# Attention scores by queries with the mask added on VectorE, and gate products in four column quarters

**Profiler page.** How to read it: one execution, slowest core, us unless ns; L and a number is a source line. 1 busy time by engine, 2 the same in 40 slices (tenths; PEclk the granted TensorE clock), 3 DMA queues, 4 the chain that set the end, 5 groups by cost and what they waited for, 6 DMA issues and landing times.

```text
span 1118.7 us, 19688 instructions
## 1 busy us (share of the span) xinstructions
PE 1061.4 (95%) x6382; PEld 880.2 (79%) x6384; DVE 705.1 (63%) x1146; ACT 523.6 (47%) x890; POOL 177.6 (16%) x202
## 2 busy tenths in 40 slices
PE   7999998249999999999988999999999999999998
PEld 4888887138888888888777888888888888888886
DVE  2454545874525122212229998888988888988986
ACT  1222222223433222222227667666667666766664
POOL 3122120561222221212133520000000000000000
PEclk9999999579999999999999999999999999999999
DMA  5676663427151111111240001001001000100101
GB/s 175 178 234 189 198 178 94 155 67 257 43 196 38 46 38 46 38 47 39 94 162 29 11 1 62 14 0 56 19 0 47 28 0 0 56 0 0 38 1 38
DMA packets 38783, 81.38 MB, mean 73 GB/s; under 512 B 8511, under 2 KB 9151, under 8 KB 38740
## 3 DMA queue, kind: packets, MB, share of 16 engines
q1 hardware_dynamic: 33476, 64.54, 18.0%
q0 software_dynamic: 5264, 16.26, 4.8%
HBM read 62.69 MB, written 19.40 MB: 73 GB/s over the span
## 4 chain that ended last, share of the span: by engine, by line
PE 90%; DVE 6%; DMA 2%; issue 1%; ACT 0%; POOL 0%; SPq 0%; DVEq 0%; POOLq 0%
PE ps L1494 8%; PE ps L1496 7%; PE ps L1495 7%; PE ps L1482 7%; PE ps L1481 7%; PE ps L1480 7%; PE ps L1407 4%; PE ps L1409 4%; PE ps L1408 4%; PE ps L1386 4%; PE ps L1388 4%; PE ps L1387 4%; PE ps L1291 4%; PE ps L1257 3%; PE ps L1265 2%; PE ps L1396 2%
## 5 line engine op out<-in xcount | busy, mean ns | idle before, releaser
L1494 PE MATMUL ps<-wout_hi,gT_hi 128*128 128x512 f32 x384 | 151.5, 394 | 2.1 <-DVE gT_lo L1172 2.1
L1496 PE MATMUL ps<-wout_hi,gT_lo 128*128 128x512 f32 x384 | 149.7, 390 | 0.0
L1495 PE MATMUL ps<-wout_lo,gT_hi 128*128 128x512 f32 x384 | 149.5, 389 | 0.0
L821 ACT ACTIVATE den<-ps 128x512 f32<-128x512 f32 x96 | 57.4, 598 | 158.9 <-PE ps L1482 158.9
L1480 PE MATMUL ps<-x2T_hi,win_hi 128*128 (+1 forms) x336 | 130.9, 390 | 0.9 <-DVE num L1151 0.9
L1482 PE MATMUL ps<-x2T_hi,win_lo 128*128 (+1 forms) x336 | 130.8, 389 | 0.0
L1481 PE MATMUL ps<-x2T_lo,win_hi 128*128 (+1 forms) x336 | 130.7, 389 | 0.0
L1145 DVE TENSOR_TENSOR num<-num,ps 128x512 f32<-128x512 f32 x96 | 65.8, 686 | 44.2 <-ACT num L822 44.0
L1045 DVE TENSOR_TENSOR xT_lo<-ps,xT_hi 128x512 fp32r<-128x512 f32 x27 | 18.7, 691 | 117.3 <-ACT xT_hi L759 117.3
L1407 PE MATMUL ps<-w_hi,hT_hi 128*128 x208 | 86.3, 415 | 1.3 <-DVE y_sb L1058 1.3
L766 ACT ACTIVATE hT_hi<-ps 128x512 fp32r<-128x512 f32 x52 | 30.9, 597 | 117.3 <-PE ps L1396 66.3
(11 more groups left out here) (196 smaller groups left out, 2198.4 us busy)
## 6 DMA issues: line engine op xcount, KB each, us to landing
w_raw<-moe_w SPq DMA_DIRECT2D x32, 512.0 KB, 6.0
qk_in<-qk SPq DMA_DIRECT2D x32, 448.0 KB, 4.2
v_in<-v SPq DMA_DIRECT2D x32, 260.0 KB, 3.2
x_rows<-x_sb SPq DMA_DIRECT2D x32, 192.0 KB, 2.1
out<-out_sb SPq DMA_DIRECT2D x24, 256.0 KB, 2.1
x_raw<-y_rows SPq DMA_DIRECT2D x22, 256.0 KB, 2.6
wout_raw<-moe_w_out SPq DMA_DIRECT2D x4, 1024.0 KB, 7.8
win_raw<-moe_w_in POOLq DMA_DIRECT2D x16, 224.0 KB, 4.1
```

The source lines that it names most:

```text
L1494: mm(bank, gT_hi[:, gs, tok], wout_hi[:, f, :], start=f == 0, stop=False, skip_group_check=True)
L1495: mm(bank, gT_hi[:, gs, tok], wout_lo[:, f, :], start=False, stop=False, skip_group_check=True)
L1496: last = mm(bank, gT_lo[:, gs, tok], wout_hi[:, f, :], start=False, stop=f == FD - 1, skip_group_check=True)
```

**Old kernel.**

- median of 3 runs: 1120.19 us
- the profiled execution: 1120.65 us, span 1118.7 us
- TensorE (PE) busy: 1061.4 us, 95%
- VectorE (DVE) busy: 705.1 us, 63%
- ScalarE (ACT) busy: 523.6 us, 47%
- GpSimd (POOL) busy: 177.6 us, 16%

**Task.**

```python
def _attn_ref(q, k, v, mem_k, mem_v):          # B, H, S, D = 4, 8, 768, 64
    chunk, left_ctx, right_ctx = (32, 16, 8)   # 8 memory keys
    scale = 1.0 / np.sqrt(D)
    for c in range(S // chunk):
        ...
        k_full = np.concatenate([mem_k, k_ctx], axis=2)
        v_full = np.concatenate([mem_v, v_ctx], axis=2)
        scores = scale * np.matmul(q_c, k_full.transpose(0, 1, 3, 2))
        scores = scores - np.max(scores, axis=-1, keepdims=True)
        a = np.exp(scores)
        a = a / (np.sum(a, axis=-1, keepdims=True) + 1e-09)
        out[:, :, c_start:c_end] = np.matmul(a, v_full)

def _moe_ref(x, modality_id, w_gate, modality_bias, w1, w2):  # x: 3072 x 512, 8 experts, F = 1024
    logits = x @ w_gate + modality_bias[modality_id]
    e_idx = np.argmax(logits, axis=1)
    ...                                        # softmax of the logits, gate_w = that of the chosen expert
        h = np.maximum(x[mask] @ w1[e], 0.0)
        out[mask] = gate_w[mask, None] * (h @ w2[e])

def _moe2_ref(x, w_in, w_out, a, b):           # 512 -> 2048 -> 512
    h = x @ w_in
    ...                                        # P: cubic in h; Q: 1 + |b0||h| + |b1|h^2
    return (P / (Q + 1e-06)) @ w_out
```

**Patch.** Scores are computed once, by queries. VectorE scales them and adds a mask read from SBUF, writes the result to SBUF and reduces it there; ScalarE takes the exp head by head with the maximum as its bias. TensorE transposes the probabilities, ScalarE copies them out of PSUM, and the product with v is as before. The gate's product is turned: the weights, padded to 32 columns, are the stationary operand, and each of the four pieces of the model dimension has its own 32 columns of the array; ScalarE copies the four partial sums along with the next block's transposed x, and one more product adds them. The selector matrices and GpSimd's clearing of their tile are gone. Each engine's order of work changes with this, and ahead of the first blocks stand 18 filling products where there were 12. The diff, without declarations:

```diff
-FILL = {-1: 6, 0: 6}
+FILL = {-1: 12, 0: 6}
 QK_SLOTS, V_SLOTS, X_SLOTS = 4, 4, 4
 KINDS = 3
...
-def selectors():
-
-    sel = np.zeros((AUG, KINDS, HEADS, KEYS), np.float32)
-    for at in range(HEADS):
-        sel[at, :, at, :] = 1
-        sel[HEADS + at, :, at, :] = 1
+def masks():
+
+    m = np.full((QB, KINDS, KEYS), NEG, np.float32)
+    m[:, :, :NMEM] = 0
     for kind, j in enumerate((0, 1, BPS - 1)):
         w = window_start(j)
         for c in range(CPB):
             first = j * QB + c * CHUNK
             lo, hi = max(0, first - LEFT), min(SEQ, first + CHUNK + RIGHT)
-            sel[2 * HEADS + c, kind, :, NMEM:] = NEG
-            sel[2 * HEADS + c, kind, :, NMEM + lo - w:NMEM + hi - w] = 0
-    small = np.zeros((P, 2 * QB), np.float32)
-    for c in range(CPB):
-        small[2 * HEADS + c, c * CHUNK:(c + 1) * CHUNK] = 1
-    small[:QB, QB:] = np.eye(QB)
-    return bf16_bits(sel.reshape(AUG, -1)), bf16_bits(small)
+            m[c * CHUNK:(c + 1) * CHUNK, kind, NMEM + lo - w:NMEM + hi - w] = 0
+    return m
 
 
...
         load_qk(0)
-        sp.dma_start(small[:, :], small_bits.bitcast(BF16)).then_inc(small_in_a, 16)
-        sp.wait_ge(sel_zero, 1)
-        sp.dma_start(sel[0:AUG, :, :, :].rearrange("p w h k -> p (w h k)"), sel_bits.bitcast(BF16)).then_inc(sel_in, 16)
+        sp.dma_start(mask[:, :, :], mask_rows).then_inc(mask_in, 16)
         load_qk(1)
         load_v(0)
         load_qk(2)
         sp.dma_start(ident[:, :], consts[:, 0:P]).then_inc(ident_in, 16)
-        sp.dma_start(wg[:, :, :], w_gate.rearrange("(c p) e -> p c e", p=P)).then_inc(wg_in, 16)
+        sp.dma_start(wg[:, :, :], w_gate).then_inc(wg_in, 16)
+        sp.dma_start(quads[:, :], quad_rows).then_inc(wg_in, 16)
...
-        nc.gpsimd.memset(sel[:, :, :, :], 0.0).then_inc(sel_zero, 1)
...
-        def nmT_evac(n):
-            act.wait_ge(nmT_done, n + 1)
-            if n < 2:
-                act.wait_ge(aug_set, n + 1)
-            nc.scalar.activation(aug[0:2 * HEADS, n % 2, :], ps[0:2 * HEADS, PL, NMT], ACT.Copy).then_inc(nmT_out, 1)
-
-        def exps(n):
-
+        def exps(n, half):
+
+            act.wait_ge(max_done, 2 * n + half + 1)
+            if n >= 1:
+                act.wait_ge(pT_done, 2 * n + half - 1)
+            for i in range(HH):
+                at = half * HH + i
+                last = nc.scalar.activation(probs[:, half, i, :], masked[:, half, i, :], ACT.Exp, bias=negmax[:, n % 2, at:at + 1])
+            last.then_inc(exp_done, 1)
+
+        def pT_evac(n):
+            if n >= 1:
+                act.wait_ge(pv_done, n)
+            for half in range(2):
+                act.wait_ge(pT_done, 2 * n + half + 1)
+                nc.scalar.activation(pT[:, half, :, :], ps[:, PPT0 + half, 0:HH * QB], ACT.Copy).then_inc(pT_out, 1)
+
+        def xTg_evac(n):
+
+            if is_block(n):
+                act.wait_ge(xTg_done, n + 1)
+            if is_block(n - 1):
+                act.wait_ge(part_done, n)
             if n >= 2:
-                act.wait_ge(pv_done, n - 1)
-            for half in range(2):
-                act.wait_ge(st_done, 2 * n + half + 1)
-                nc.scalar.activation(pT[:, n % 2, half * HH:(half + 1) * HH, :], ps[:, PST0 + half, 0:HH * QB], ACT.Exp,
-                                     scale=float(DH) ** -0.5).then_inc(exp_done, 1)
-
-        def xTg_evac(n):
-            act.wait_ge(xTg_done, n + 1)
-            if n >= 2:
-                act.wait_ge(gate_done, n - 1)
-            nc.scalar.activation(xTg[:, n % 2, :, :], ps[:, PX, 0:DC * QB], ACT.Copy).then_inc(xTg_out, 1)
-
-        for n in range(-1, NB):
+                act.wait_ge(gate_done, n - 2)
+            cols = slice(0 if is_block(n) else DC * QB, XG if is_block(n - 1) else DC * QB)
+            nc.scalar.activation(xTg[:, n % 2, cols], ps[:, PX, cols], ACT.Copy).then_inc(xTg_out, 1)
+
+        for n in range(-2, NB + 1):
             if is_block(n + 1):
-                nmT_evac(n + 1)
-                exps(n + 1)
-            if is_block(n):
+                exps(n + 1, 1)
+                pT_evac(n + 1)
+            if n >= 0:
                 xTg_evac(n)
+            if is_block(n + 2):
+                exps(n + 2, 0)
 
 
         act.wait_ge(ldiff_done, 1)
...
-        def maxima(n):
-
-            for half in range(2):
-                dve.wait_ge(s_done, 2 * n + half + 1)
-                V.tensor_reduce(negmax[:, half * HH:(half + 1) * HH], ps[0:QB, PS0 + half, :].rearrange("p (h k) -> p h k", h=HH),
-                                AX.X, ALU.max, negate=True).then_inc(negmax_done, 1)
-            dve.wait_ge(negmax_done, 2 * n + 2)
+        def maxima(n, half):
+
+            dve.wait_ge(s_done, 2 * n + half + 1)
+            if n == 0:
+                dve.wait_ge(mask_in, 16)
             if n >= 1:
-                dve.wait_ge(nmT_done, n)
-            V.tensor_copy(nm[:, 0, :], negmax[:, :]).then_inc(nm_done, 1)
-            dve.wait_ge(nm_done, 2 * n + 1)
-            V.tensor_tensor(nm[:, 1, :], negmax[:, :], nm[:, 0, :], ALU.subtract).then_inc(nm_done, 1)
+                dve.wait_ge(exp_done, 2 * n + half - 1)
+            V.scalar_tensor_tensor(masked[:, half, :, :], ps[0:QB, PS0 + half, :].rearrange("p (h k) -> p h k", h=HH),
+                                   float(DH) ** -0.5, mask[:, kind_of(n):kind_of(n) + 1, :].to_broadcast([QB, HH, KEYS]),
+                                   ALU.mult, ALU.add).then_inc(mask_added, 1)
+            dve.wait_ge(mask_added, 2 * n + half + 1)
+            V.tensor_reduce(negmax[:, n % 2, half * HH:(half + 1) * HH], masked[:, half, :, :], AX.X, ALU.max,
+                            negate=True).then_inc(max_done, 1)
 
         def normalise(n):
 
...
         for n in range(-2, NB):
+            if is_block(n + 1):
+                maxima(n + 1, 1)
             if is_block(n):
                 normalise(n)
             if is_block(n + 2):
-                maxima(n + 2)
+                maxima(n + 2, 0)
 
 
         dve.wait_ge(consts_in, 16)
...
-        def mask_to_scores(n):
-
-            if n == 0:
-                pe.wait_ge(sel_in, 16)
-                pe.wait_ge(small_in_a, 16)
-            if n >= 1:
-                pe.wait_ge(nm_done, 2 * n)
-            for half in range(2):
-                mm(ps[0:QB, PS0 + half, :], small[:, 0:QB], sel[:, kind_of(n), 0:HH, :].rearrange("p h k -> p (h k)"),
-                   start=True, stop=False, skip_group_check=True)
-
         def scores(n):
             pe.wait_ge(qk_inn[n % QK_SLOTS], 16 * (n // QK_SLOTS) + 16)
+            if n >= 1:
+                pe.wait_ge(mask_added, 2 * n)
             for i in range(HEADS):
-                ins = mm(ps[0:QB, PS0 + i % 2, (i // 2) * KEYS:(i // 2 + 1) * KEYS], qT(n, i), kT(n, i),
-                         start=False, stop=True, skip_group_check=True)
+                ins = mm(ps[0:QB, PS0 + i % 2, (i // 2) * KEYS:(i // 2 + 1) * KEYS], qT(n, i), kT(n, i), start=True, stop=True)
                 if i >= HEADS - 2:
                     ins.then_inc(s_done, 1)
 
-        def scores_T(n):
-
-            for i in range(HEADS):
-                mm(ps[:, PST0 + i % 2, (i // 2) * QB:(i // 2 + 1) * QB], kT(n, i), qT(n, i),
-                   start=i < 2, stop=False, skip_group_check=True)
-
-        def negmax_T(n):
-            pe.wait_ge(nm_done, 2 * n + 2)
-            if n >= 1:
-                pe.wait_ge(nmT_out, n)
-            mm(ps[0:2 * HEADS, PL, NMT], nm[:, :, :].rearrange("p v h -> p (v h)"), small[0:QB, QB:2 * QB],
-               start=True, stop=True, skip_group_check=True).then_inc(nmT_done, 1)
-
-        def shift_scores_T(n):
-            pe.wait_ge(nmT_out, n + 1)
+        def p_transposes(n):
             for half in range(2):
+                pe.wait_ge(exp_done, 2 * n + half + 1)
+                if n >= 1:
+                    pe.wait_ge(pT_out, 2 * n + half - 1)
                 for i in range(HH):
-                    last = mm(ps[:, PST0 + half, i * QB:(i + 1) * QB], sel[:, kind_of(n), half * HH + i, :], aug[:, n % 2, :],
-                              start=False, stop=True, skip_group_check=True)
-                last.then_inc(st_done, 1)
+                    last = T(ps[:, PPT0 + half, i * QB:(i + 1) * QB], probs[:, half, i, :], ident[0:QB, 0:QB])
+                last.then_inc(pT_done, 1)
 
         def pv(n):
             pe.wait_ge(v_inn[n % V_SLOTS], 16 * (n // V_SLOTS) + 16)
             if n >= 1:
                 pe.wait_ge(x_done, n)
             for half in range(2):
-                pe.wait_ge(exp_done, 2 * n + half + 1)
+                pe.wait_ge(pT_out, 2 * n + half + 1)
                 for i in range(HH):
                     h = 2 * i + half
-                    last = mm(ps[0:QB, PV0 + h // HH, (h % HH) * VW:(h % HH + 1) * VW], pT[:, n % 2, half * HH + i, :],
+                    last = mm(ps[0:QB, PV0 + h // HH, (h % HH) * VW:(h % HH + 1) * VW], pT[:, half, i, :],
```

(117 more changed lines are left out.)

**Forecast.** TensorE was taken to bound the attention stage; a 4.3 us loop period would save 34 us over 31 blocks, with start and tail about -37 us. It predicted 1083 us, 1070 to 1102 in 8 of 10 cases, faster 0.92.

**Effect.** Faster: a run takes 2.6% less time than it did.

The changed kernel took 1090.93 us (median of 4 runs, 1086.56 to 1094.40), the kernel before beside it 1119.9 us: a ratio of 0.9738, interval 0.9702 to 0.9774. It is faster by 29 us. The profiled execution, 1086.56 us, is the fastest of the four; the other three were granted a mean clock of 0.967 or 0.968, this one 0.976.

The account below looks back on a forecast made before the run.

Parts of the forecast that it names:

- 37 were forecast: Whole kernel: period saving 34 us over 31 blocks, plus the start's gain, less about 0.5 us in the tail; together about -37 us.
- TensorE bounds the stage before: Attention stage: TensorE is busy for all 60 us of the stretch at full clock, 5.4 us a block; VectorE and ScalarE do not bind.
- some 3.8 us of TensorE's work would be left in a block: Attention stage: after work is taken off and probability transposes added, TensorE keeps some 3.8 us of its 5.4 us a block.
- 2.09 were booked: TensorE work removed per block: transposed scores 0.97 us, their shift 0.37, mask products 0.65, small transpose of the maxima about 0.1.
- 0.65 were booked: Eight added transposes of the probabilities on TensorE: about 0.65 us a block, from four of the same shape taking 0.37.
- the gate would cost 0.5 us in place of 0.76: Gate product on TensorE: eight 96-column loads, 0.76 us, become 32-column loads in separate quarters and one sum, about 0.5.
- a loop through the engines sets a period of about 4.3 us: Attention block: half's exps, transposes, evacuation, product with v and normalisation, plus gaps and TensorE's order, give about 4.3 us.
- ScalarE would hold some 3.4 us of work in a block and VectorE 3.8: Attention block: ScalarE gains eight 128-column exps at about 0.24 us, reaching 3.4; VectorE gains two 512-wide passes, reaching 3.8.
- the start no longer spends the 4.8 us of waiting for the selector matrix: Start of the stage: the 4.8 us wait goes, partly taken back by the longer way through the first block.
- The strongest way to a slower kernel: Attention stage: small waits bring TensorE 1.2 GHz, 3.8 us become up to 7.6, time near 1190 us; slower overall 0.06.

**Why the prediction was right, and where it was not.**

The time of 1090.9 us lies in the forecast range of 1070 to 1102, 8 us above the 1083 of the forecast itself, and the direction was right. The main cause of the gain is the shorter period of TensorE in the attention stage: 4.32 us a block where it was 5.43, since the second, transposed scores, their shift and the mask products are gone. In the profiled execution that gives 33.0 us over 31 periods; 6.4 us more are won at the start, 6.5 are lost in one gap and 0.3 at the end, and the logits come 32.6 us earlier. A stall that was not in the forecast hides how much the change is worth: without it the kernel took 1080.2 us, 40 less than before, where 37 were forecast. With the gate's part of the change alone the kernel took 1116.8 us beside 1120.3; with the attention part alone (and the ids in rows) 1078.1 us. So nearly all comes from the attention part.

- That TensorE bounds the stage before, and that leaving work off it pays: right. It is busy for 60.00 of 60 us, and 5.43 us a block became 4.32.
- That some 3.8 us of TensorE's work would be left in a block (the terms as written give 3.7): this step was too low. It is 4.15 us, measured by making ScalarE's exps shorter (2.44 to 1.32 us), after which TensorE's period stops at 4.15. What was taken off was sized well: transposed scores, shift, mask and the small transpose fill 1.07 + 0.32 + 0.56 + 0.14 = 2.09 us from start to start, and 2.09 were booked. What was missed is that the parts that stay change with what follows them. The scores take 1.04 us when 96-row transposes follow them, and took 0.84 when the transposed scores, also on 64 rows, followed: 0.2 us more. The eight transposes take 0.64 us ahead of other transposes and 0.81 ahead of the products in column quarters, where 0.65 were booked. The gate's parts save 0.21 us and not 0.26. Together: 5.43 - 2.09 + 0.20 + 0.81 - 0.21 = 4.14 us, the 4.15 measured. That the order causes the 0.20 is read from the rows; no run changed it alone. The rows fit, as the changed kernel's first scores, with filling products on 128 rows behind them, also take 1.05 us from start to start. The Trainium skill, TensorEngine Tiling (Array Packing), section Tiling Modes, says that changing the tiling mode, and not just the tile, drains TensorE; the traces fit it, with 0.13 us at the step into the quarters in one kernel and 0.17 in the other.
- That the gate would cost 0.5 us in place of 0.76: the parts are 0.30 and 0.16, as forecast, in place of 0.68 from start to start, but with the step into the quarters the gain is 0.08 us a block when that part is made alone. Together with the new attention it is none: with the old form of the gate the period was 4.20 us, with the new one 4.32, since there the 0.30 us of partial products lie in the loop of the next point; the times, 1078.1 and 1080.2 us, are not told apart.
- That a loop through the engines sets a period of about 4.3 us: a loop does set it and the number was right, but it is another loop, and it matters less. The forecast added exps, transposes, evacuation, the product with v and normalisation. The loop in the trace holds neither of the last two: ScalarE's eight exps (2.44 us), the rest of the second half's transposes (0.53), the partial gate products (0.30), the transposes of x up to ScalarE's start on them (0.59), and its evacuation of x up to the next exps (0.47), 4.3 us together. With exps of about half the length the period fell to 4.15 us, and with the partial products out of the loop (the old form of the gate) to 4.20, each time to the sum of TensorE's own parts. So the loop is what lies on top of TensorE's own work, 0.17 us a block. That 4.3 came out is largely luck: the terms written down come to 3.65 us, the rest was put on for gaps, and an exp of 128 columns was put at 0.24 us and takes 0.305 (2.44 over 8).
- That ScalarE would hold some 3.4 us of work in a block and VectorE 3.8: by the rows they are 3.96 (2.44 for the exps, 0.95 and 0.57 for the evacuations of the probabilities and of x) and 3.77 (2.72 for mask and maxima, 1.05 to normalise). VectorE was right; for ScalarE the exps were put too short, and the terms as written give 3.2.
- That the start no longer spends the 4.8 us of waiting for the selector matrix, and pays part of it back on the longer way through the first block: the first product with v came 6.4 us earlier, at 15.50 in place of 21.90 us. The scores start 5.3 us earlier, and from there to the product it is 6.9 us in place of 8.1, so nothing was paid back. The forecast counted the wait and not what came with it, half the clock behind it: the first scores took 2.03 us before and take 1.12 now.
- Not foreseen at all: the loss near 46 us. With the modality ids laid out in rows and nothing else different, the changed kernel took 1080.2 us in place of 1090.9; the same edit on the kernel before changed nothing (ratio 1.0010, interval 0.9997 to 1.0023). So 10.7 us, by the medians, of what the shorter period won were given back there. SyncE's queue is held up by the 3,072 pieces of 8 bytes in both kernels, for 7 us; at 5.43 us a block the next load of queries and keys still comes in time, at 4.32 it does not. In the profiled execution this costs 6.5 us: 2.6 of waiting, and the rest in the 9 us at half clock that follow. Why the medians differ by 4 us more than that was not traced.
- The strongest way to a slower kernel, half the clock through the whole stage, did not come: TensorE waits some 0.2 us inside its transposes in every block, and the granted clock stays at 1.00 from 60 to 120 us. A single gap of 2.6 us did bring it down to 0.50, for about two blocks.

**What to carry to other kernels.**

When an engine's work is to shrink, count the steps between its parts as well as the parts: take the distance from start to start, and ask what will follow each part in the new order, since a part that stays can take longer once its neighbour is gone. When the period of a pipelined loop shrinks, look at every stall off the path that the old period hid, above all one-off transfers in the queue that also feeds the loop: the slack of a load issued four blocks ahead shrinks with the block. Where the granted clock is lower in one stretch than in its neighbours, look for the gap ahead of it: the gap costs its own length and the slow stretch behind it.

**What the runs showed of the hardware.**

- A load of 3,072 pieces of 8 bytes (24 KB) held SyncE's queue for 4.5 us at the issue behind it in the changed kernel and 5.05 us in the kernel before; as 96 pieces of 256 bytes the same issue took 0.43 us. The Trainium skill, DMA: Bandwidth & Descriptors, section Specifications, asks for pieces of at least 512 bytes for full rate; the traces agree in direction: the load landed 7.3 us after its issue (6.8 in the kernel before), and as pieces of 256 bytes, still below 512, after 4.6. What cost time here was the queue behind it.
- After TensorE had idled for 2.6 us, up to 49.29, the granted clock was 0.50 from 49 to 58 us, with TensorE busy for 8.71 of those 9 us. A wait of 0.5 us, in the kernel with one exp instruction a half, left it at 1.00.
- In a block, 0.13 to 0.17 us pass at the step from products over the full width to products in 32-column quarters, and 0.2 us when transposes on 96 rows, and not more products on 64 rows, follow the scores in pairs of 64 rows.
- ScalarE's exp of 96x128 with the maximum as bias costs 0.305 us each in a row of eight; of 96x512 without a bias it costs 0.66 each (1.32 over 2). So 512 columns cost 1.22 us in four pieces and 0.66 in one; how much of the difference is the bias, no run shows apart.
